# Reordering the first tile's softmax, its neighbours' maxima and the rounding of weights in an attention and two-layer MLP kernel

### Which function is being tuned?

```python
kv_pool = kv.reshape(B, H // r, r, W // r, r, C).mean(axis=(2, 4))
k = v = kv_pool.reshape(B, -1, C) @ w_sr
s = scale * (q @ k.transpose(0, 2, 1))
s = s - s.max(-1, keepdims=True)
a = np.exp(s)
a /= a.sum(-1, keepdims=True) + 1e-09
x = a @ v
h = x @ w_in1                                   # 128 -> 2048
x = (np.maximum(h, 0) + alpha * np.minimum(h, 0)) @ w_out1
h = x @ w_in2
out = (h * (1 / (1 + np.exp(-1.702 * h)))) @ w_out2
```

### Which lines change?

VectorE now takes the token maximum of tile 0 as soon as it can, and of tile 1's five chunk maxima it does one behind that, one behind the softmax loop and three behind the first down weights. The sums of tile 0 are turned ahead of the low part of the first down weights. ScalarE rounds each exponential right after it was made, with all pieces of the first up weights rounded before the row of maxima is copied, and the last scores of tile 1 behind it. TensorE makes those scores after the spreading matmuls. The wait for the split queries in the loop is put one step earlier on TensorE.

```diff
@@ ScalarE
             scores_to_sbuf(0, 4)
-            first_up_hi(1)
+            for i in range(1, PIECES):
+                first_up_hi(i)
+            max_to_sbuf()
             scores_to_sbuf(0, KC - 1)
-            first_up_hi(2)
-            max_to_sbuf()
-            for c in range(KC + 1):
-                if c < KC:
-                    first_exponentials(c)
-                if c >= 1:
-                    first_exponentials_hi(c - 1)
-                if c == 1:
-                    first_up_hi(3)
+            for c in range(KC):
+                first_exponentials(c)
+                first_exponentials_hi(c)
@@ VectorE, token_max, part 0
                     dve.wait_ge(chunk_max_done, b * (KC - 1) + (KC - 1))
+                    if first(b):
+                        dve.wait_ge(denom_done, 1)
@@ VectorE, the prologue
-            first_max_at = {8: 1, 10: 2}
+            first_max_at = {7: 1}
...
+            first_chunk_max(2)
             first_chunk_max(3)
             last_keys_lo()
             first_chunk_max(KC - 2)
             first_chunk_max(KC - 1)
+            first_token_max()
             chunk_max(0, 1)
-            first_token_max()
-            chunk_max(0, 2)
-            chunk_max(0, 3)
-            chunk_max(0, 4)
             dve.wait_ge(max_row0_made, 1)
             for c in range(KC + 3):
...
             dve.wait_ge(lines_cleared, 2)
-            chunk_max(0, 5)
+            chunk_max(0, 2)
             attended_lo(0)
+            dve.wait_ge(sums0_made, 1)
+            first_sums_turned()
             first_down_lo(0)
             relu_lo(0, 0)
-            dve.wait_ge(sums0_made, 1)
-            first_sums_turned()
+            chunk_max(0, 3)
+            chunk_max(0, 4)
             relu_lo(0, 1)
-            dve.wait_ge(denom_done, 1)
+            chunk_max(0, 5)
             token_max(0, 0)
             first_down_lo(DOWN_LO_AT[1])
+            relu_lo(0, 2)
             token_max(0, 1)
-            relu_lo(0, 2)
             token_max(0, 2)
@@ TensorE, scores
-                if c == 0:
-                    pe.wait_ge(q_split, b + 2)
+                if first(b) and c == 0:
+                    pe.wait_ge(q_split, 2)
@@ TensorE, tile
                 for f in range(CH):
+                    if score and f == 1:
+                        pe.wait_ge(q_split, t + 3)
                     up(t, 1, f)
@@ TensorE, the prologue
             step.then_inc(max0_turned, 1)
-            scores(0, KC - 1)
             pe.wait_ge(col_max_done, 1)
...
             step.then_inc(max0_spread, 1)
+            scores(0, KC - 1)
             pe.wait_ge(scores_out, KC)
```

### Where does the old version spend its time?

One profiled execution on the slowest core, in us unless ns is written; L12 is line 12 of the kernel. 1 busy time (PEld: TensorE's weight loads), 2 busy tenths in 40 slices (PEclk: granted clock), 3 DMA queues, 4 the chain that ended last, 5 costly groups with the idle time before them and its releaser, 6 DMA issues.

```text
span 1300.2 us, 19669 instructions
## 1 busy us (share of the span) xinstructions
PE 1285.4 (99%) x5657; PEld 1055.4 (81%) x5657; DVE 984.4 (76%) x1740; ACT 908.9 (70%) x1574; POOL 412.9 (32%) x319
## 2 busy tenths in 40 slices
PE   7999999999999999999999999999999999999998
PEld 5778888888888888888888888888888888888886
DVE  7787877867777778687787786877867768778765
ACT  4766777767767776777767776777777667776765
POOL 4655134053151340522504315224053151340400
PEclk9999999999999999999999999999999999999999
DMA  9000001001000010000000100000001000000000
GB/s 380 19 17 25 25 8 32 13 20 32 8 24 24 8 32 8 24 24 14 26 21 12 32 8 24 24 8 32 16 16 32 8 24 24 8 24 8 17 17 9
DMA packets 17935, 36.81 MB, mean 28 GB/s; under 512 B 3456, under 2 KB 3584, under 8 KB 17280
## 3 DMA queue, kind: packets, MB, share of 16 engines
q1 hardware_dynamic: 17632, 36.54, 8.5%
q10 hardware_dynamic: 288, 0.07, 0.0%
HBM read 30.22 MB, written 6.39 MB: 28 GB/s over the span
## 4 chain that ended last, share of the span: by engine, by line
PE 97%; DVE 1%; DMA 1%; SPq 0%; ACT 0%; issue 0%; DVEq 0%
PE ps_y L846 14%; PE ps_y L850 14%; PE ps_y L847 14%; PE ps_h L850 13%; PE ps_h L846 13%; PE ps_h L847 13%; PE ps_x L846 3%; PE ps_x L847 2%; PE ps_x L850 2%; PE ps_s L846 2%; PE ps_s L850 2%; PE ps_s L847 2%; DMA down_full<-kvT 1%; DVE running_max L655 0%; PE ps_y L905 0%; SPq L310 0%
## 5 line engine op out<-in xcount | busy, mean ns | idle before, releaser
L739 DVE SCALAR_TENSOR_TENSOR g_lo<-ps_h,g_hi 128x512 fp32r<-128x512 f32 x384 | 262.6, 689 | 190.6 <-ACT g_hi L528 185.4
L380 POOL TENSOR_TENSOR s_sb<-s_sb,max_sb 128x512 f32<-128x512 f32 x138 | 178.5, 1330 | 683.6 <-DMA max_sb<-max_row 683.6
L532 ACT ACTIVATE g_full<-ps_h 128x512 f32<-128x512 f32 x384 | 229.8, 599 | 189.4 <-PE ps_h L850 178.7
L528 ACT ACTIVATE g_hi<-ps_h 128x512 fp32r<-128x512 f32 x384 | 226.4, 596 | 150.6 <-PE ps_h L850 149.9
L846 PE MATMUL ps_y<-g_hi,down_hi 128*128 128x512 f32 x768 | 298.9, 389 | 0.0
L850 PE MATMUL ps_y<-g_lo,down_hi 128*128 128x512 f32 x768 | 298.9, 389 | 0.0
L847 PE MATMUL ps_y<-g_hi,down_lo 128*128 128x512 f32 x768 | 298.8, 389 | 0.0
L749 DVE TENSOR_TENSOR g_lo<-g_full,g_hi 128x512 fp32r<-128x512 f32 x384 | 264.9, 696 | 42.2 <-ACT g_hi L536 35.6
L850 PEld LDWEIGHTS ps_y<-g_lo,down_hi 128*128 128x128 f32 x768 | 144.2, 188 | 30.1
L392 POOL TENSOR_TENSOR exp_sum<-exp_sum,s_sb 128x512 f32<-128x512 f32 x92 | 140.2, 1524 | 89.5 <-ACT s_sb L509 88.8
L846 PEld LDWEIGHTS ps_y<-g_hi,down_hi 128*128 128x128 f32 x768 | 144.2, 188 | 30.0
(11 more groups left out here) (172 smaller groups left out, 1721.1 us busy)
## 6 DMA issues: line engine op xcount, KB each, us to landing
inv_sb<-inv_row SPq DMA_DIRECT2D x24, 256.0 KB, 3.1
outT<-out_sb SPq DMA_DIRECT2D x24, 256.0 KB, 2.0
q_raw<-qT SPq DMA_DIRECT2D x23, 256.0 KB, 2.7
max_sb<-max_row SPq DMA_DIRECT2D x23, 256.0 KB, 3.1
w_raw<-kvT SPq DMA_DIRECT2D x4, 512.0 KB, 5.4
kv_raw<-kvT SPq DMA_DIRECT2D x4, 512.0 KB, 11.8
g_full<-kvT SPq DMA_DIRECT2D x2, 512.0 KB, 7.8
down_full<-kvT SPq DMA_DIRECT2D x2, 512.0 KB, 9.4
```

The lines of the kernel that those rows point to most:

```text
L380: nc.gpsimd.tensor_tensor(s_sb[:, c, :], s_sb[:, c, :], max_sb[:], ALU.subtract).then_inc(diff_done, 1)
L528: nc.scalar.activation(g_hi[:, f % RING, :], ps_h[:, f % RING, :], ACT.Relu).then_inc(act_done, 1)
L532: nc.scalar.activation(g_full[:, f % RING, :], ps_h[:, f % RING, :], ACT.Gelu_apprx_sigmoid).then_inc(act_done, 1)
L739: nc.vector.scalar_tensor_tensor(g_lo[:, f % RING, :], ps_h[:, f % RING, :], 0.0, f32(g_hi[:, f % RING, :]), ALU.max, ALU.subtract).then_i ...
```

### How long did it take before?

| | |
|---|---|
| Median of 3 runs | 1303.65 us (1303.17 to 1303.68) |
| Profiled execution, its own time | 1302.04 us |
| Span of that profile | 1300.2 us |
| TensorE matmuls (PE) busy | 1285.4 us, 99% |
| VectorE (DVE) busy | 984.4 us, 76% |
| ScalarE (ACT) busy | 908.9 us, 70% |
| GpSimd (POOL) busy | 412.9 us, 32% |
| Granted TensorE clock, mean | 0.999 of full |

### What did the forecast say?

TensorE, 99% busy, bounds the kernel; only the first 55 us has room, through VectorE. Attention output 3.5 us earlier, part given back, leaves 2.2 us at step 3's matmul, hence 1301.5 us, range 1300.4 to 1302.9.

### Did it help?

Run time stayed within half a per cent, down by 0.16%.

The changed kernel takes 1300.93 us (median of 20 runs, 1300.55 to 1302.6), the kernel before 1303.3 us in the same comparison (20 runs, 1302.08 to 1303.69). The ratio is 0.9984, 95% interval 0.9978 to 0.9991: faster by 2.4 us. The two profiled executions took 1302.04 and 1300.55 us, 1.5 us apart; each is lower than, or as low as, the lowest of its kernel's 20 runs.

A forecast was written before the change was run, and what follows sets the result against it.

The forecast's parts named there:

- The loop is full of matmuls and keeps what it takes: Tile loop: back-to-back matmuls, TensorE 99% busy, on which the change has no hold; only the first 55 us has room.
- The row of maxima was ready while VectorE worked off tile 1's maxima: Prologue: tile 0's row ready at 29.5 us, subtractions at 31.34 behind three tile 1 maxima; they would begin 2.2 us earlier.
- Part is given back: Tile 0, steps 1 to 3: four tile 1 maxima ahead of relu_lo; step 3's matmul at 48.8 instead of 51.09, gaining 2.2 us.
- Afterwards VectorE catches up: Tile 0 after step 3: the mixing matmuls would give VectorE time to catch up; no size was given.
- The slow first matmuls of attention would run at full clock: Tile 0's attention: first matmuls took 0.77 and 0.63 us against 0.40; fills would keep TensorE busy at full clock.
- The whole gain was put down to VectorE's order: Prologue: the path runs through VectorE; moving the maxima out of the way starts subtractions 2.2 us earlier, x_hi 3.5 us earlier.
- The way to the other side: Prologue and tile 0: lost exponential overlap and maxima meeting GpSimd, losses of 1 to 2 us, give 1304.5; slower 0.03.

### Why was the prediction right, and where its reasons were not?

The forecast was 1301.5 us with a range of 1300.4 to 1302.9, a gain of 2.15 us on the 1303.65 known then; the kernel took 1300.93 us, 2.4 under the 1303.3 of the kernel before. The main cause: tile 0's softmax and attention, which stand between the last scores and the first MLP, end 3.5 us earlier (the rounded attention output, `x_hi`, is copied at 38.27 us instead of 41.82), and TensorE no longer idles 3.6 us ahead of them and so keeps its full clock. In the traces 1.5 us of that is left at the end of the first tile. That the median gained 0.9 us more than the two profiled executions is in part the clock's; how much was not measured.

- *The loop is full of matmuls and keeps what it takes.* Right. The lead was 1.5 us at the first copy of the output and 1.5 us at the last.
- *The row of maxima was ready while VectorE worked off tile 1's maxima; the subtractions would begin 2.2 us earlier.* Right: 29.11 us instead of 31.34, and the attention output 3.5 us earlier as said.
- *Part is given back, since tile 1's maxima now stand ahead of `relu_lo` (the low part of the activated features, on VectorE) of steps 1 and 2; the matmul that reads it in step 3 gains 2.2 us.* Right in mechanism, too large: it gained 1.78 us (51.09 to 49.31). TensorE waited 1.64 and 0.60 us for VectorE. The term that was off is VectorE's time for an operation, 0.6 to 0.7 us with one maximum at 1.3. The maximum took 1.19, as foreseen, but one low part of weights took 1.02, and that is most of the 0.4 us. ScalarE, earlier itself, had handed the second layer's weights to GpSimd, which ran beside them at 42.4 to 45.8 us; in the kernel before it began at 45.9.
- *Afterwards VectorE catches up.* Right in the main: the next wait of TensorE for an operand is at the division by the softmax's sums, at 72.8 us. Yet the lead went from 1.78 to 1.6 us by then, and to 1.5 there, while the forecast carried its 2.2 us to the end unchanged.
- *The slow first matmuls of attention would run at full clock.* Right, but it entered no term of the sum. Filling the gap alone brought 0.90 us in the median and 0.45 us in the trace. The profiles of the two kernels lie only 1.5 us apart, the medians 2.4. So the forecast of 2.15 us was 0.65 too large for what it described, the lead in the traces, and the median's further gain, which it did not have, made up for it. That the number came out this close is luck.
- *The whole gain was put down to VectorE's order.* This is what failed. VectorE's new order alone brought 0.30 us (0.45 without one execution of 2923.59 us). ScalarE's and TensorE's new orders alone brought 1.73, with the subtractions as late as before. The whole diff brought 1.89 to 2.37. The parts do not add up, and as the intervals reach 1.2 us to each side, only the whole and ScalarE's and TensorE's part are clear of nothing. With VectorE's order alone TensorE kept a gap of 1.8 us and the clock fell to 0.67 of full; with that gap filled it came to 0.93. With the rounding alternating as before but all else changed it came to 1.22, against 1.89 for the whole on that chip. With the old order of VectorE the gap was 1.5 us, and the time went with the mean clock of the execution (1300.81 to 1301.42 us at 1.000, 1302.40 to 1302.85 below it).
- *The turning of tile 0's sums got no price.* It has one: with it alone put back, only 0.74 us of the gain was left. VectorE, the engine that is short here, idled 0.62 us, and two of tile 1's maxima slid beside GpSimd's work, 2.39 us instead of 1.47. The two comparisons are from different chips, so the size, over 1 us, is rough; in the traces it is 1.37 us at the low matmul of step 3.
- *The way to the other side, 1304.5 us, by exponentials no longer overlapping and maxima meeting GpSimd.* The first half was the wrong way round: with the overlap put back the kernel was 0.67 us slower, since the first rounded exponential, for which TensorE waits, came 0.4 us later. The second half happened, in small.

What stays open: the six undisturbed executions with VectorE's old order have a median of 1301.05 us, 2.1 under the kernel before of that chip, as much as the whole change brought on two others. None of them has a trace, the changed kernel did not run on that chip, and VectorE's old order with the gap filled to the end was not tried. So it is not shown that the reordering of VectorE is worth anything beyond keeping the clock up. Nor is it shown why the median of the kernel before lies further above its profiled execution than that of the changed kernel. The profiled execution, with a mean clock of 0.999, had one low stretch, at 34 to 38 us. The traces of three other kernels have another at 12 to 18 us, ahead of the change, which delayed tile 0's subtractions by 0.5 to 1.8 us; whether the executions at 0.997 (37 of 95) had that one as well is not on record.

A version that beats both kernels came out of it: `relu_lo` of steps 2 and 3 ahead of the parts of tile 1's token maximum, two low parts of weights later, one of GpSimd's operations ahead of the row of tile 1's maxima and three between that row and its return by DMA. It takes 1299.05 us, 3.98 under the kernel before.

### What carries over to other kernels?

When an engine off the critical path works for two consumers, put a price on its queue, operation by operation, at the durations that it will have beside its new neighbours. A lead that one engine wins is kept only if the next short resource is freed over the same stretch: here a lead of 2 to 3 us of TensorE's melted until GpSimd's work was moved as well, and that paid only after it was kept off three tiny copies. Test the parts of a reordering alone and together, and look at the clock of each execution: 0.3, 1.7 and 1.9 us do not add up, and one profiled execution can be over 1 us away from its kernel's median.

### What did the hardware show that was not expected?

- Beside GpSimd a copy in SBUF can last as long as GpSimd's operation, whatever its own size. Three copies of 32x16 took 0.56 us when GpSimd was idle and 3.63 us when it ran operations of about 1.3 us. A subtraction of two SBUF tensors of 128x512 went from 0.69 to about 1.7 us, a rounding from 0.42 to 1.51. It does not always come to that: in the same trace a rounding at 69.14 us, while GpSimd was busy too, took 0.44 us. relu_lo, which reads one operand from PSUM, stayed at 0.64 to 0.69 us beside GpSimd. The Trainium skill, "SBUF — State Buffer", section "SBUF: two separate sides", says that the port pair these two engines share is an exclusive lock, held for the whole instruction, for operations of VectorE in a 2-port mode or, against a GpSimd operation that reads SBUF, with two inputs in SBUF. The trace agrees for the subtraction and for relu_lo; for the copies and the rounding the durations fit a lock, but in which mode they ran no trace shows.
- A short gap can be enough for TensorE's clock, and the same gap need not be. Behind an idle stretch of 3.6 us it was 0.60 of full over 4 us in the profile; behind 1.8 us, 0.67 and 0.82; behind 1.5 us, 0.68. Early in the prologue TensorE waits for the pooled inputs, and there 1.78 us in one trace were followed by half the clock and 1.72 us in the changed kernel's by the full clock (the wait, then the window of 12 to 14 us with the clock third from the end):

```profile
10.74 0.49 PE L861 MATMUL ps_x<-pooled,wsr_sb 128*128 128x128 f32 x2 [1.78 <-DVE pooled L800]
...
12.00:14.00 2.00, 1.75 (x6) 0.84 (x4) 1.24 (x2) 0.91 (x3) 0.87 (x2) 0.50 1.03 414
```

```profile
10.75 0.49 PE L859 MATMUL ps_x<-pooled,wsr_sb 128*128 128x128 f32 x2 [1.72 <-DVE pooled L798]
...
12.00:14.00 2.00, 1.08 (x5) 0.56 (x4) 1.39 (x2) 0.82 (x3) 0.88 (x2) 1.00 1.03 412
```

- While the clock was low, matmuls of 512 columns started 0.43 us apart (34.45 and 34.88 us in the kernel before) and not 0.23, the lower level of 1.2 GHz. The Trainium skill, "TensorE: Matmul & The Clock Gate", section "Wait — 56ns, not 53.3ns?", gives 426.7 ns from start to start at the lower level, and the trace agrees.
